# Two chunks on four quarters of the array, and ScalarE for the smallest level, in a fused attention and expert kernel

### Which function is being tuned?

```python
# r, k, v: (2, 8, 768, 48)
for t in range(S):
    cur = einsum('bhd,bhe->bhde', u * k[t], v[t])
    y[t] = einsum('bhd,bhde->bhe', r[t], state + cur)
    state = w * state + einsum('bhd,bhe->bhde', k[t], v[t])
x = y as (1536, 384)
p = domain_probs / domain_probs.sum(-1)
x = sum over 4 experts of p[:, e] * (relu(x @ w1[e]) @ w2[e])     # 384 -> 1024 -> 384
out = elu(x @ w_in) @ w_out                                       # 384 -> 2048 -> 384
```

### What does the change do?

In `scores` and `output` the loops run level by level with both chunks inside, and the second chunk's heads change sides, so that the four matmuls of a level lie on the four quarters of the array. The two chunks of an attention output lie in two banks; one of them is also the bank of the even first step, which brings waits for the evacuation and for the low part. The update of a unit is issued one unit earlier, and VectorE's order is changed around it. The smallest level (blocks of 4) of keys and queries is made by ScalarE, one channel scale for each place in a block. The vector `u` is loaded as one row and spread by a matmul with ones; half of the first tile's moves start earlier, from SyncE's queue; and in the last ReLU tile the gated sums are emptied before they are added up.

```diff
-        psH2 = [ps(f"psH{i}") for i in range(2)]
+        psYH = ctx.enter_context(nc.psum_tensor("psYH", [P, 2, 512], F32))
+        psH2 = [psYH[:, 1, :], ps("psH1")]
-        psY = ps("psY")
+        psY = psYH[:, 0, :]
+        def y_chunk(c):
+            return psYH[:, c, TW:TW + CH]
...
-            sp.dma_start(un[:, :, :]..., u_row.broadcast_to([P, GP * D2])).then_inc(un_in, 16)
+            sp.dma_start(un_row, u_row).then_inc(un_in, 16)
...
             load_vl(3)
+            sp.wait_ge(xlo_done, 1)
+            for to, rows in tails(0, (1,)):
+                sp.dma_start(to, rows).then_inc(moved, 16)
             load_weights(2)
+            load_rk(5)
+            sp.wait_ge(xlo_done, GP - 1)
+            for to, rows in tails(0, (0,)):
+                sp.dma_start(to, rows).then_inc(moved, 16)
+            load_nat(5)
             load_weights(3)
-            load_rk(5)
-            load_nat(5)
...  # VectorE: keys and queries
-                for l in range(NL):
+                for l in range(SMALL if v else 0, NL):
...  # VectorE, units from LAG on
                     mask(2 * u + 1)
+                    states(u)
...
+                if j < JS:
+                    low_step(j)
+                if u + 1 < NU:
+                    dots(u + 1)
                 if u + 2 < NU:
                     keys(u + 2)
                     queries(u + 2)
                 if j < JS:
-                    low_step(j)
-                if u < NU:
-                    states(u)
-                if j < JS:
                     low_step(j + 1)
-                if u + 1 < NU:
-                    dots(u + 1)
...  # VectorE, after the last ReLU tile
+            for o in range(KT):
+                gate_out(E - 1, NT - 1, o, last[o])
+            add_out(E - 1, NT - 1, 2, last[2])
...  # ScalarE
+            def small_levels(v):
+                b, g = v % 2, v % GP
+                act.wait_ge(rk_in[home(v)], 32 * loads(v))
+                if v >= 2:
+                    act.wait_ge(a_mm, 2 * v - 2)
+                for l in range(SMALL):
+                    n = LV[l]
+                    for e in range(n // 2):
+                        nc.scalar.activation(lvl(kc[:, b, l, :], n // 2)[:, :, e], first(kT[home(v)], n)[:, :, e],
+                                             ACT.Copy, scale=power(g, n // 2 - 1 - e))
+                        ins = nc.scalar.activation(lvl(rs[:, b, l, :], n // 2)[:, :, e],
+                                                   second(rT[home(v)], n)[:, :, e], ACT.Copy, scale=power(g, e))
+                ins.then_inc(small_done, 1)
...  # TensorE
+            def scores(u):
...
                 for l in range(NL):
-                    for hd in range(2):
-                        rows = slice(HP * hd, HP * hd + D)
-                        mm = pe.matmul(psA[a % 2][HB * hd:HB * (hd + 1), l * HB:(l + 1) * HB],
+                    for c in range(2):
+                        cols = slice(c * HB, (c + 1) * HB)
+                        for hd in range(2):
+                            rows, to = slice(HP * hd, HP * hd + D), hd ^ c
+                            mm = pe.matmul(psA[c][HB * to:HB * (to + 1), l * HB:(l + 1) * HB],
                                            kc[rows, u % 2, l, cols], rs[rows, u % 2, l, cols], ...)
...  # local
+                    if u >= LAG:
+                        pe.wait_ge(hlo_done, 2 * (u - LAG) + 1)
...
+            def output(u):
+                pe.wait_ge(vl_in[home(u)], 16 * loads(u))
+                pe.wait_ge(am_done, 2 * u + 2)
                 for l in reversed(range(NL)):
-                    for hd in range(2):
-                        rows = slice(HB * hd, HB * (hd + 1))
-                        pe.matmul(second(y[HP * hd:HP * hd + D, :], b), ...
+                    for c in range(2):
+                        for hd in range(2):
+                            at = hd ^ c
+                            rows = slice(HB * at, HB * (at + 1))
+                            mm = pe.matmul(second(y_chunk(c)[HP * hd:HP * hd + D, :], LV[l]), ...
+                mm.then_inc(b_mm, 1)
...  # carried
+                    if i == 2:
+                        pe.wait_ge(b_mm, u + 1)
...  # first_step
+                if j % 2 == 0 and LAG + j // 2 <= NU:
+                    pe.wait_ge(xlo_done, LAG + j // 2)
...  # the loop over units
                     local(2 * u + 1)
-                    if u >= LAG:
-                        update(u)
+                    if LAG <= u < NU - 1:
+                        update(u + 1)
...
-                    output(2 * u)
-                    output(2 * u + 1)
+                    output(u)
                     carried(u)
                     if u + 1 < NU:
-                        pe.wait_ge(st_done, states_to(u))
-                        scores(2 * u + 2)
-                        scores(2 * u + 3)
+                        scores(u + 1)
+                        if u < LAG:
+                            update(u + 1)
```

More of the change, by code:

```diff
@@ L53 @@
 T_LEAD = TG - NT
+SMALL = 1
 W_BEFORE = KT + KT * NT * (E - 1)
@@ L170, in build @@
         gateT = acc[0:E * (TOK // P), free + GP * CH:free + GP * CH + P]
-        psH2 = [ps(f"psH{i}") for i in range(2)]
+        un_row = pb0[0:1, 2 * VL:2 * VL + GP * D2]
+        ones = pb0[0:1, 2 * VL + GP * D2:2 * VL + GP * D2 + P]
+        psYH = ctx.enter_context(nc.psum_tensor("psYH", [P, 2, 512], F32))
+        psH2 = [psYH[:, 1, :], ps("psH1")]
         psA = [ps(f"psA{i}") for i in range(2)]
         psW2 = [ps(f"psW{i}") for i in range(2)]
-        psY = ps("psY")
+        psY = psYH[:, 0, :]
         psP = ps("psP")
@@ L181, in build @@
         un_in = sem("un_in")
+        ones_done = sem("ones_done")
+        un_mm = sem("un_mm")
+        un_done = sem("un_done")
         ident_got = sem("ident_got")
@@ L203, in build @@
         rs_done = sem("rs_done")
+        small_done = sem("small_done")
         r0_done = sem("r0_done")
@@ L213, in build @@
         am_done = sem("am_done")
+        b_mm = sem("b_mm")
         o_mm = sem("o_mm")
@@ L254, in powers, with power @@
             return psP[0:DP, :].rearrange("p (g n) -> p g n", g=GP)[:, g:g + 1, k * HS:(k + 1) * HS]
+        def power(g, n):
+            return pw[:, g:g + 1, n:n + 1].rearrange("p g n -> p (g n)")
         def heads_of(u):
@@ L259, in heads_of, with copied @@
             return [slice(0, D), slice(HP, DP)] if split else [slice(0, DP)]
+        def copied(u, i):
+            return u + u // GP + i + 1
         def x_unit(k, u, rows):
@@ L264, in x_unit, with tails @@
             return x3[rows, k, :] if qq == 0 else x[rows, k, qq - 1, t * TW:(t + 1) * TW]
-        def tails(t):
+        def tails(t, heads=(0, 1)):
             part = HP - D
@@ L270, in tails, with by_chunk @@
                      x3[HP * hd + part * g:HP * hd + part * (g + 1), :, :].bitcast(F32))
-                    for hd in range(2) for g in range(KT)]
+                    for hd in heads for g in range(KT)]
         def y_unit(rows):
-            return psY[rows, 0:TW]
+            return psYH[rows, :, TW:TW + CH]
+        def y_chunk(c):
+            return psYH[:, c, TW:TW + CH]
+        def by_chunk(ap):
+            return ap.rearrange("p (c t) -> p c t", c=2)
         def added(u, i):
@@ L311, in load_rk @@
                     sp.wait_ge(r0_done, old + 1)
+                    if old:
+                        sp.wait_ge(small_done, old)
                 sp.dma_start(kT[b], k_t[v]).then_inc(rk_in[b], 16)
@@ L338, in _ @@
             load_rk(0)
-            sp.dma_start(un[:, :, :].rearrange("p i d -> p (i d)"), u_row.broadcast_to([P, GP * D2])).then_inc(
-                un_in, 16)
+            sp.dma_start(un_row, u_row).then_inc(un_in, 16)
             load_nat(0)
@@ L463, in _ @@
             wait(pool, padded, 2 * EARLY + 1)
-            wait(pool, un_in, 16)
+            wait(pool, un_done, 1)
             products(0)
@@ L547, in evacuate @@
             def evacuate(u):
[L548 to L551, removed]
+                for i, rows in enumerate(heads_of(u)):
+                    dve.wait_ge(xhi_done, copied(u, i))
+                    ins = nc.vector.tensor_tensor(by_chunk(x_unit(1, u, rows)), y_unit(rows),
+                                                  by_chunk(x_unit(0, u, rows).bitcast(F32)), ALU.subtract)
                 ins.then_inc(xlo_done, 1)
@@ L584, in _ @@
             nc.vector.memset(am[:, :, :], 0.0).then_inc(warm, 1)
+            nc.vector.memset(ones, 1.0).then_inc(ones_done, 1)
             nc.vector.memset(vv[:, :, :, :, :, D:HP].rearrange("p b a c h d -> p (b a c h) d"), 0.0).then_inc(padded, 1)
@@ L597, in _ @@
             queries(0)
+            keys(1)
             dots(0)
-            keys(1)
             queries(1)
@@ L625, in _, with gate_out, add_out @@
                 if j < JS:
-                    low_step(j)
-                if u < NU:
-                    states(u)
-                if j < JS:
```

(133 more changed lines are left out.)

### Where does the old version spend its time?

The page is one execution under the profiler, slowest core; times in us unless marked ns, Lnnn a source line. Parts: engine busy times, 40 slices in busy tenths (PEclk is TensorE's granted clock), DMA queues, the critical chain, the costliest instruction groups (busy, mean ns, idle before and its releaser), DMA issues.

```text
span 707.8 us, 14591 instructions
## 1 busy us (share of the span) xinstructions
PE 695.5 (98%) x5755; PEld 595.0 (84%) x5755; DVE 337.2 (48%) x795; ACT 173.2 (24%) x304; POOL 198.6 (28%) x250
## 2 busy tenths in 40 slices
PE   8799999999999999999999999999999999999998
PEld 5699999999998888888888888888788888788886
DVE  7876776767421323141313152332565455645454
ACT  1231111111142111331111321213342324422232
POOL 8878555555353000350001520003500004400000
PEclk9999999999999999999999999999999999999999
DMA  8956554444253000130000320001400002001011
GB/s 231 254 158 183 154 139 117 114 111 117 68 177 103 1 0 0 59 119 0 0 0 0 96 82 0 0 0 44 133 1 0 0 0 67 22 1 44 4 40 44
DMA packets 26398, 47.53 MB, mean 67 GB/s; under 512 B 4160, under 2 KB 15728, under 8 KB 26224
## 3 DMA queue, kind: packets, MB, share of 16 engines
q1 hardware_dynamic: 26064, 46.70, 22.2%
q10 hardware_dynamic: 288, 0.20, 0.1%
HBM read 43.31 MB, written 2.38 MB: 65 GB/s over the span
## 4 chain that ended last, share of the span: by engine, by line
PE 88%; DVE 5%; DMA 2%; SPq 2%; POOL 1%; issue 1%; ACT 1%; ACTq 0%; POOLq 0%; DVEq 0%
PE psW L823 10%; PE psW L824 9%; PE psW L825 9%; PE psH L823 8%; PE psH L824 8%; PE psH L825 8%; PE psA L824 6%; PE psA L825 6%; PE psA L823 6%; PE psY L824 4%; PE psY L825 4%; PE psY L823 4%; PE psA L853 3%; PE psY L886 2%; PE psY L903 1%; DMA arena<-in_r_t 1%
## 5 line engine op out<-in xcount | busy, mean ns | idle before, releaser
L410 POOL TENSOR_TENSOR w_lo<-raw,w_hi 128x768 fp32r<-128x768 f32 x48 | 90.5, 1896 | 349.5 <-ACT w_hi L712 349.1
L823 PE MATMUL psW<-h_hi,w_hi 128*128 128x512 f32 (+1 forms) x384 | 136.7, 356 | 2.0 <-DVE h_lo L681 1.9
L825 PE MATMUL psW<-h_hi,w_lo 128*128 128x512 f32 (+1 forms) x384 | 134.0, 349 | 0.0
L824 PE MATMUL psW<-h_lo,w_hi 128*128 128x512 f32 (+1 forms) x384 | 134.0, 349 | 0.0
L823 PE MATMUL psH<-x,w_hi 128*128 (+1 forms) x324 | 111.0, 343 | 2.2 <-DMA x<-x 2.1
L825 PE MATMUL psH<-x,w_lo 128*128 (+1 forms) x324 | 110.8, 342 | 0.0
L824 PE MATMUL psH<-x,w_hi 128*128 (+1 forms) x324 | 110.8, 342 | 0.0
L823 PEld LDWEIGHTS psW<-h_hi,w_hi 128*128 128x128 f32 x384 | 72.4, 189 | 14.4 <-issue 2.9
L825 PEld LDWEIGHTS psW<-h_hi,w_lo 128*128 128x128 f32 x384 | 72.5, 189 | 9.4
L824 PEld LDWEIGHTS psW<-h_lo,w_hi 128*128 128x128 f32 x384 | 72.5, 189 | 9.2
L641 DVE SCALAR_TENSOR_TENSOR h_lo<-psA,h_hi 128x512 fp32r<-128x512 f32 x36 | 24.9, 691 | 102.1 <-ACT h_hi L734 102.1
(11 more groups left out here) (110 smaller groups left out, 992.3 us busy)
## 6 DMA issues: line engine op xcount, KB each, us to landing
raw<-in_w_units SPq DMA_DIRECT2D x48, 384.0 KB, 3.0
arena<-in_rows SPq DMA_DIRECT2D x20, 288.0 KB, 2.8
arena<-in_v_l SPq DMA_DIRECT2D x20, 240.0 KB, 3.7
arena<-p_scratch SPq DMA_DIRECT2D x1, 2304.0 KB, 10.3
out<-acc SPq DMA_DIRECT2D x9, 256.0 KB, 2.1
arena<-in_k_t SPq DMA_DIRECT2D x20, 112.0 KB, 2.5
arena<-in_r_t SPq DMA_DIRECT2D x20, 112.0 KB, 3.5
arena<-in_rows SPq DMA_DIRECT2D x40, 48.0 KB, 2.7
```

The costliest lines, as they stand in the source:

```text
L410: nc.gpsimd.tensor_tensor(w_lo[:, f, :], raw[:, f % RAW, :], w_hi[:, f, :].bitcast(F32), ALU.subtract).then_inc(w_done, 1)
L823: pe.matmul(o, a_hi, b_hi, start=start, stop=False, skip_group_check=True)
L824: pe.matmul(o, a_hi, b_lo, start=False, stop=False, skip_group_check=True)
L825: return pe.matmul(o, a_lo, b_hi, start=False, stop=stop, skip_group_check=True)
```

### What were the times without the change?

| what | us |
|---|---|
| median of 3 runs | 708.22 (708.19 to 712.35) |
| profiled execution, time and span | 709.6, 707.8 |
| TensorE busy in the span | 695.5 (98%) |
| VectorE, ScalarE, GpSimd busy | 337.2, 173.2, 198.6 |
| TensorE busy in 0 to 40 us | 33.6 |
| TensorE, GpSimd, VectorE busy in 120 to 140 us | 20.00, 10.60, 15.00 |

### Faster or slower?

Run time went down by 2.4%.

The changed kernel takes 691.01 us (median of 6, 690.37 to 693.45) against 708.23 us (median of 6). The ratio is 0.9756, 95% interval 0.9726 to 0.9785: 2.4% faster, 17 us. The profiled execution's span went from 707.8 to 689.1 us.

The account below looks back on a forecast made before the run. The attention stage was taken to be bound by the tensor engine, hardly idle outside the first 40 us. The terms 20 + 2 + 1 + 1 + 1 - 1 - 4 gave 20 us faster, 688 us, range 681 to 699.

Parts of the forecast that it names:

- The overlap: Output and scores on four quarters: 0.42 us saved in output, 0.57 in scores, 1.0 us a unit, 20 us in all.
- the order: Carried part: earlier updates and states take out its waits, 0.1 us a unit by estimate, 2 us more.
- the border: Expert boundary: may give 1 us.
- the waits for GpSimd's keys: Update wants its keys one unit earlier while GpSimd makes the low weights: some three units can't get shorter, 4 us back.
- A 64-column record: Output and scores: at an update record's rate, 17.5 ns with 64 moving columns for 48, 40 records take about 0.70 us.
- Earlier updates and states: Carried part: its waits go, 0.1 us a unit by estimate, 2 us.
- Twenty units: Units beside expert steps: each gains 1.0 us in output and scores, 20 us.
- Half the moved rows: First tile, which waits 2.1 us for the moved rows: sending half earlier is worth 1 us.
- another 1 us for work taken off it: Lead: it loses a few VectorE levels and a broadcast, 1 us.
- GpSimd binds: 40 to 60 us, GpSimd 18.10 us busy: some three units can't get shorter while it makes the low weights, 4 us back.
- The shared bank: Even first step waits for the output's evacuation, local part for the low half of the same bank: 1 us in all.
- The other side: Output and scores: quarters don't overlap across chunks, shared bank exposes 0.7 us of evacuation in each of 20 units: 722 us.

### Why was the prediction right?

The forecast was 688 us with a range of 681 to 699, and 691.01 us was measured. The mechanism held: TensorE bounds the units beside the expert steps, and the overlap of the two chunks on the four quarters is the main cause of the gain. With the loops turned round alone, so that the chunks follow one another with everything else as changed, the kernel takes 702.08 us: 11 of the 17 us. Some 3 to 4 us more are the new order of VectorE and of the updates, which alone takes the kernel before to 705.52 us. What is left, 2 to 3 us, lies mostly behind the attention: by the traces before and after, 2.25 us are gained there, of them a wait of 1.48 us at the border of the ReLU and ELU layers that is gone in the changed kernel. With the order alone, without the edit to the gated sums, that wait is still 1.48 us; no run undid that edit by itself.

That the sum came so near is in part luck. The overlap was put at 20 us and gave 11 to 14: 11 by turning the loops round, and 14 is the whole way from the order alone to the changed kernel, with the lead and the border in it. Other terms made up for part of this: the order gave 3 to 4 us for 2, the border 1.48 for 1, and the waits for GpSimd's keys cost 3.0 us for 4.

Point by point:

- *A 64-column record costs 64/48 of an update record, 17.5 ns, so 40 records take 0.70 us and a unit gains 1.0 us.* The scores' records came to 18.5 ns (0.74 us for 40), the output's to 14 ns (0.56 us). So the two pieces gained 0.53 and 0.56 us, 1.09 together, about as forecast. The Trainium skill, TensorEngine Tiling (Array Packing), section Tiling Modes, says that the 64x64 tiles work independently and may load weights and multiply in parallel. The trace agrees: 28 and 32 ns a record on two quarters, 14 and 18.5 on four.
- *Earlier updates and states take the waits out of the carried part, 0.1 us a unit, 2 us.* They did, and gave more: with the order alone, 17 units went from 135.7 to 131.6 us, 0.24 a unit, 0.17 of it in the carried part. But the sum left out a new cost in the same place. In undisturbed units the carried part grew from 0.34 to 0.61 us. Its records stop in the middle, where the kernel makes the second chunk's part wait until the output of both chunks is through; some 0.09 of the 0.27 us go away when VectorE makes all levels. This takes 0.27 us off the 1.09, 0.82 left.
- *Twenty units gain the full 1.0 us.* Between the 7th and the 24th unit, 17 times 0.82 would be 13.9 us, and against the order alone the changed kernel gained 11.4 there (131.6 to 120.2). The rest went into new waits: 1.5 us for GpSimd's keys and 1.1 us in one unit's scores, whose cause the trace does not show.
- *Half the moved rows are sent earlier, worth 1 us in the lead, and another 1 us for work taken off it.* The first expert step still waits 2.0 us, now put down to the evacuation. The fifth unit starts 1.96 us earlier (35.00 for 36.96 us), which is the sum of the two terms, but that they are its cause is not shown. With all levels on VectorE the fifth unit starts at 36.87 us, but in that trace the granted clock was 0.50 in 36 to 38 us, and 1.00 there before and after the change. With the order alone, which leaves the order of the lead as it was, the first expert step already starts at 32.98 us, for 34.70 in the kernel before. So single traces of the lead differ by as much as is to be explained. For the whole kernel VectorE's relief was worth nothing: with all levels on VectorE it takes 689.51 us.
- *GpSimd binds while it makes the low weights, 4 us back.* The waits for its keys were 3.0 us in three waits (1.50, 1.16 and 0.37), GpSimd was 19.29 us busy in 40 to 60 us, for 18.10 before, and of the 1.96 us that the fifth unit was early 0.95 were left at the seventh. Right in kind, nearly in size.
- *The shared bank costs about 1 us.* In the changed kernel the even first step waits 0.7 us once behind the lead, and the local part not at all there; in the lead the local part waits 2.6 us for the evacuation, 1.3 in the kernel before. The small cost holds only by the new order. With the quarters kept and the old order, the local part waits 17 us for the low part of the even step, which shares its bank and stood behind keys, queries and their loads, and the kernel takes 714.07 us, 6 us more than before. Taking only that low part ahead of the keys brings 699.77 us.
- *The other side, 722 us: no overlap and the evacuation in the open in 20 units.* Neither happened. Even without the overlap, at 702.08 us, the shared bank cost little, since scores and the second step cover the evacuation.

With the four quarters, the old order and only that low part taken ahead, 699.77 us, 9 us are missing to the changed kernel's 691.01. Most of them are late states: the carried part then takes 0.90 us in an undisturbed unit, for 0.61, while VectorE makes the states beside it; 0.29 us over 20 units is an estimate of 6 us. The rest stays open. Earlier update, states and dots were not separated, and they cannot all be, since the states ahead of the low part need the earlier update.

### What carries over to other kernels?

Where a piece of work uses two quarters of the array, put an independent piece with the opposite quarters between its matmuls; price it from a piece of the same kernel that already uses four, and add the wait of whatever adds to the result next. The two outputs written at once lay in two banks here (one bank was not tried), and a bank taken from another tile ties that tile's readers to the new writer. Before such a loan, go through the in-order program of the engine that empties the tile and move that emptying ahead of anything that waits for a load: here the loan with the old order cost more than the overlap gained.

### What did the runs show of the hardware?

Records of 64x64 output matmuls started 14 ns apart on average on four quarters (40 in 0.56 us) at a granted clock of 1.00, half of the 28 ns on two. With the loops turned round, so that the two chunks follow one another on the same four quarters, the second chunk's first record started 0.16 us before the last of the first chunk, so neighbours in the program need not alternate for some overlap.

In the kernel with four quarters and the old order, TensorE did nothing for 5.5 us up to 39.12 us, and the granted clock from 39 to 43 us was 0.50, the lower of the two levels, 1.2 GHz. The 40 output records took 1.06 us there (41.45 to 42.51 us) instead of 0.56. From the local part to the end of scores that unit took 4.85 us, and 3.32 in the changed kernel without its wait of 1.50 us: by this estimate the long wait cost 1.5 us beyond its own length.
